# Moving the reassembly of h behind x's low part in an expert loop, with two sets of hT and a longer distance at the end

### What is the reference?

```python
def _moe_ref(x, ...):                       # x 1536 x 512, 8 experts, F = 1024
    noisy_logits = x @ w_gate + log1p(exp(x @ w_noise)) * noise
    top2 = the two best experts of a token; top2_w = their softmax
    for e in range(E):
        for k in range(2):
            mask = top2[:, k] == e
            h = np.maximum(x[mask] @ w1[e], 0.0)
            out[mask] += top2_w[mask, k, None] * (h @ w2[e])

def _moe2_ref(x, w_in, w_out):              # d_ff 2048
    h = x @ w_in
    return np.maximum(0.01 * h, h) @ w_out
```

### What does the change do?

Each engine's order inside a tile is changed, and the unrolled end with it.

- `hT_hi`/`hT_lo` exist twice, taken in turn by even and odd tiles (before, the second set served the end only), and the transposed planes land in two buffers in turn.
- In the loop VectorE now does: copy of y(t-3), `halve(t)`, x's low part for t+1, `join(t-1)`, hT's low parts for t-1. ScalarE: store of y(t-3), `halve(t)`, x's high part, `join(t-1)`, hT's high parts, which now wait for the second product of tile t-3 instead of t-2.
- Distance two is kept to the end, and the order there is first(30), second(28), transpose of h(30), second(29), second(30). ScalarE copies the last three y's out.
- The sums of the first four token tiles move from GpSimd to VectorE, behind its work on the expert tiles.

```diff
-NEAR = TILES - 4
+LOOPED = BY_PE + 2
 # SyncE, transposing the planes
-                    if t > BY_PE:
-                        sp.wait_ge(joined[part], t - BY_PE)
-                    sp.dma_start_transpose(hT_halves[:, part]...
+                    if t >= BY_PE + 2:
+                        sp.wait_ge(joined[part], t - BY_PE - 1)
+                    sp.dma_start_transpose(hT_halves_of[t % 2][:, part]...
 # GpSimd
-                if i == TW:
-                    for m in range(TW):
-                        combine_early(m)
 # ScalarE
+            def hT_of_row(t, odd):
+                act.wait_ge(tiles_done, t)
+                act.wait_ge(joined[0], t - BY_PE + 1)
+                for part in range(2):
+                    nc.scalar.activation(half_of(hT_of[odd][0], part), h_row[...], ACT.Relu).then_inc(hT_hi_ready, 1)
+            def y_out(t, bank):
+                act.wait_ge(tiles_done, t + 2)
+                act.wait_ge(y_stored, 16 * t)
+                nc.scalar.copy(y_row[:], bank).then_inc(y_ready, 1)
-            def tile(t):
+            def tile(t, odd):
                 halve(t)
                 xT_out(t + 1)
-                act.wait_ge(tiles_done, t)
-                hT_of_row(t - 1, 0)
-                hT_of_row(t - 1, 1)
-                store_row(t - 2)
-                join(t)
+                join(t - 1, 1 - odd)
+                hT_of_row(t - 1, 1 - odd)
...
+                    store_row(t - 3)
+                    tile(t, (LOOPED + i) % 2)
...
             h_out(TILES - 1, last_h_row)
-            hT_of_bank(BY_PE, last_hT_hi)
+            join(TILES - 2, TILES % 2)
+            hT_of_row(TILES - 2, TILES % 2)
+            y_out(TILES - 3, y_bank)
+            hT_of_bank(TILES - 1, BY_PE)
+            y_out(TILES - 2, last_y_bank)
+            y_out(TILES - 1, y_bank)
 # VectorE
-            def tile(t):
+            def tile(t, odd):
                 halve(t)
                 xT_out(t + 1)
-                y_out(t - 2)
-                hT_of_row(t - 1, 0)
-                hT_of_row(t - 1, 1)
-                join(t)
+                join(t - 1, 1 - odd)
+                hT_of_row(t - 1, 1 - odd)
...
+                    y_out(t - 3)
+                    tile(t, (LOOPED + i) % 2)
...
+            y_out(TILES - 5)
+            tile(TILES - 2, TILES % 2)
+            y_out(TILES - 4)
+            join(TILES - 2, TILES % 2)
+            hT_of_row(TILES - 2, TILES % 2)
+            hT_of_bank(TILES - 1)
...
+            for m in range(TW):
+                combine(0, m)
             for m in range(TW):
                 f_xT_out(0, m, 0)
 # TensorE
-            second_of(TILES - 2, older, free_after=TILES - 3, between=lambda: turn_h(BY_PE, last_h_row))
-            second_of(TILES - 1, newer, free_after=NEAR - 1, bank=last_y_bank, hi=last_hT_hi, lo=last_hT_lo)
+            second_of(TILES - 3, (TILES - 3) % 2, before_last, free_after=TILES - 4)
+            turn_h(BY_PE, last_h_row)
+            second_of(TILES - 2, TILES % 2, old, bank=last_y_bank)
+            second_of(TILES - 1, (TILES - 1) % 2, newer, free_after=TILES - 3)
```

More of the change, by code:

```diff
@@ L181, in build @@
             x_first = sb("x_first", [P, FIRST, DM], where=room)
-            last_h_row = x_first[:, 0:F // DM, :].rearrange("p r d -> p (r d)")
+            last_h_row = x_ring[:, 4:4 + F // DM, :].rearrange("p r d -> p (r d)")
             xT_hi = sb("xT_hi", [P, KD, P], F32R, where=room)
@@ L187, in build @@
             hT_lo = sb("hT_lo", [P, KF, P], F32R, where=room)
-            last_hT_hi = sb("last_hT_hi", [P, KF, P], F32R, where=room)
-            last_hT_lo = sb("last_hT_lo", [P, KF, P], F32R, where=room)
+            odd_hT_hi = sb("odd_hT_hi", [P, KF, P], F32R, where=room)
+            odd_hT_lo = sb("odd_hT_lo", [P, KF, P], F32R, where=room)
+            hT_of = [(hT_hi, hT_lo), (odd_hT_hi, odd_hT_lo)]
             h_halves = sb("h_halves", [P, 2, 2, BANK], U16, where=room)
             y_row = sb("y_row", [P, DM], where=room)
-            hT_halves = sb("hT_halves", [P, 2, 2, BANK], U16, where=room)
+            even_hT_halves = sb("even_hT_halves", [P, 2, 2, BANK], U16, where=room)
+            odd_hT_halves = x_first[:, 0:F // DM, :].rearrange("p r d -> p (r d)").bitcast(U16).rearrange("p (b half f) -> p b half f", b=2, half=2)
+            hT_halves_of = [even_hT_halves, odd_hT_halves]
         with ExitStack() as room:
@@ L244, in build @@
         first_picked = [sem(f"first_picked{i}") for i in range(TW)]; picked = [sem(f"picked{i}") for i in range(2)]
-        first_term = sem("first_term"); pool_term = sem("pool_term"); spare_filled = sem("spare_filled"); combined = sem("combined")
+        first_term = sem("first_term"); spare_filled = sem("spare_filled"); combined = sem("combined")
         f_x_turned = sem("f_x_turned"); f_xT_hi_ready = sem("f_xT_hi_ready"); f_xT_lo_ready = sem("f_xT_lo_ready")
@@ L443, in turn_halves @@
                     sp.wait_ge(halved[part], t - BY_PE + 1)
-                    if t > BY_PE:
-                        sp.wait_ge(joined[part], t - BY_PE)
-                    sp.dma_start_transpose(hT_halves[:, part].rearrange("p a (c m) -> p (a c) m", m=P), h_halves[:, part].rearrange("p a f -> p (a f)")).then_inc(halves_turned[part], 16)
+                    if t >= BY_PE + 2:
+                        sp.wait_ge(joined[part], t - BY_PE - 1)
+                    sp.dma_start_transpose(hT_halves_of[t % 2][:, part].rearrange("p a (c m) -> p (a c) m", m=P), h_halves[:, part].rearrange("p a f -> p (a f)")).then_inc(halves_turned[part], 16)
             for t in range(FIRST, FIRST + RING):
@@ L462, in _ @@
                 turn_halves(t)
-            for t in range(TILES - 2, TILES):
+            for t in range(TILES - 3, TILES):
                 sp.wait_ge(y_ready, t + 1)
@@ L852, in h_out, with hT_of_bank @@
                 nc.scalar.activation(to, h_bank[:], ACT.Relu).then_inc(h_ready, 1)
-            def hT_of_bank(turned_before, to=hT_hi):
+            def hT_of_bank(t, turned_before):
                 act.wait_ge(h_turned, turned_before + 1)
                 for part in range(2):
-                    nc.scalar.copy(half_of(to, part), hT_bank[:, part * BANK:(part + 1) * BANK]).then_inc(hT_hi_ready, 1)
+                    nc.scalar.copy(half_of(hT_of[t % 2][0], part), hT_bank[:, part * BANK:(part + 1) * BANK]).then_inc(hT_hi_ready, 1)
             def halve(t):
@@ L864, in halve, with join @@
                 nc.scalar.copy(h_halves[:, 0], bank_words[:, 0]).then_inc(halved[0], 1)
-            def join(t):
+            def join(t, odd):
                 act.wait_ge(halves_turned[1], 16 * (t - BY_PE + 1))
                 act.wait_ge(hT_lo_ready, t * 2)
-                nc.scalar.copy(row_words[:, 1], hT_halves[:, 1]).then_inc(joined[1], 1)
+                nc.scalar.copy(row_words[:, 1], hT_halves_of[odd][:, 1]).then_inc(joined[1], 1)
                 act.wait_ge(joined[1], t - BY_PE + 1)
[L873 to L877, removed]
+            def hT_of_row(t, odd):
+                act.wait_ge(tiles_done, t)
+                act.wait_ge(joined[0], t - BY_PE + 1)
+                for part in range(2):
+                    nc.scalar.activation(half_of(hT_of[odd][0], part), h_row[:, part * BANK:(part + 1) * BANK], ACT.Relu).then_inc(hT_hi_ready, 1)
+            def y_out(t, bank):
+                act.wait_ge(tiles_done, t + 2)
+                act.wait_ge(y_stored, 16 * t)
+                nc.scalar.copy(y_row[:], bank).then_inc(y_ready, 1)
             def store_row(t):
@@ L910, in _ @@
                 xT_out(t + 1)
-                hT_of_bank(t)
+                hT_of_bank(t, t)
                 if t == 1:
@@ L917, in _ @@
             xT_out(BY_PE + 1)
[L918 to L922, removed]
-            h_out(TILES - 1, last_h_row)
-            hT_of_bank(BY_PE, last_hT_hi)
+            tile(BY_PE + 1, (BY_PE + 1) % 2)
+            with act.Fori(0, (TILES - 2 - LOOPED) // 2) as j:
+                for i in range(2):
+                    t = j * 2 + (LOOPED + i)
+                    store_row(t - 3)
+                    tile(t, (LOOPED + i) % 2)
+            store_row(TILES - 5)
+            tile(TILES - 2, TILES % 2)
+            store_row(TILES - 4)
+            h_out(TILES - 1, last_h_row)
+            join(TILES - 2, TILES % 2)
[4 more added lines that the diff above has]
+            y_out(TILES - 1, y_bank)
             def xT_part(i, m, par):
@@ L1180, in lo_part, with y_out @@
                 return nc.vector.tensor_tensor(dst[:].rearrange("p c m -> p (c m)"), src, hi[:].rearrange("p c m -> p (c m)").bitcast(F32), ALU.subtract)
-            def y_out(t, first=False, bank=y_bank):
+            def y_out(t, first=False):
                 dve.wait_ge(tiles_done, t + 2)
@@ L1185, in y_out, with hT_of_bank @@
                     dve.wait_ge(y_stored, 16 * t)
-                nc.vector.tensor_copy(y_row[:], bank).then_inc(y_ready, 1)
-            def hT_of_bank(t, to=hT_lo, hi=hT_hi):
```

(61 more changed lines are left out.)

### What did one profiled run look like?

One profiled execution on the slowest core, in us unless ns is written; L12 is line 12 of the kernel. 1 busy time (PEld: TensorE's weight loads), 2 busy tenths in 40 slices (PEclk: granted clock), 3 DMA queues, 4 the chain that ended last, 5 costly groups with the idle time before them and its releaser, 6 DMA issues.

```text
span 765.3 us, 13129 instructions
## 1 busy us (share of the span) xinstructions
PE 735.7 (96%) x4307; PEld 597.5 (78%) x4308; DVE 411.2 (54%) x660; ACT 267.1 (35%) x440; POOL 375.8 (49%) x318
## 2 busy tenths in 40 slices
PE   8899999999999989989989899999999999999998
PEld 7677667877877778777877788888888888888886
DVE  5777562125677975777757964355443234342223
ACT  4787842213242333332333233253222222222221
POOL 8598736499999884937929943800110000000000
PEclk9999999999999999999999999999999999999999
DMA  9998836978787765745857844370211010010001
GB/s 182 237 252 244 260 121 220 374 262 219 201 239 200 219 180 148 201 142 145 225 176 192 216 117 125 98 260 1 56 30 55 27 28 27 0 55 0 1 1 55
DMA packets 129081, 110.77 MB, mean 145 GB/s; under 512 B 97800, under 2 KB 101040, under 8 KB 129008
## 3 DMA queue, kind: packets, MB, share of 16 engines
q1 hardware_dynamic: 110864, 58.45, 29.3%
q0 software_dynamic: 12464, 43.79, 19.2%
q10 hardware_dynamic: 5712, 7.99, 3.2%
HBM read 75.24 MB, written 23.59 MB: 129 GB/s over the span
## 4 chain that ended last, share of the span: by engine, by line
PE 78%; DVE 8%; DMA 7%; issue 4%; ACT 1%; POOL 1%; SPq 0%; ACTq 0%; DVEq 0%; POOLq 0%
PE p L1592 32%; PE p L1720 6%; PE p L1722 6%; PE p L1721 6%; PE p L1735 6%; PE p L1737 6%; PE p L1736 6%; DVE h_row L1204 4%; DMA x_ring<-x_tokens,token_of 3%; DMA x_by_tile<-x_ring 2%; PE p L1392 2%; PE p L1381 2%; PE p L1412 2%; PE p L1577 1%; DMA x_row<-x_by_tile 1%
## 5 line engine op out<-in xcount | busy, mean ns | idle before, releaser
L604 POOL TENSOR_TENSOR w_lo<-stage,w_hi 128x1024 fp32r<-128x1024 f32 x56 | 135.9, 2426 | 1.6
L1592 PE MATMUL p<-w_hi,xT_hi 128*128 x240 | 96.4, 402 | 14.2 <-DVE xT_lo L1180 12.9
L1209 DVE SCALAR_TENSOR_TENSOR hT_lo<-h_row,hT_hi 128x512 fp32r<-128x512 f32 x48 | 106.8, 2260 | 3.8 <-ACT hT_hi L877 3.8
L1275 DVE SCALAR_TENSOR_TENSOR f_h<-p,f_h 128x512 f32<-128x512 f32 x48 | 33.2, 691 | 119.9 <-ACT f_h L936 119.9
L1592 PE MATMUL p<-w_lo,xT_hi 128*128 x240 | 94.9, 395 | 0.0
L705 POOL DMA_INDIRECT y_pick<-y_by_tile,slots x20 | 19.5, 973 | 153.6 <-PE p L1707 129.1
L1592 PE MATMUL p<-w_hi,xT_lo 128*128 x240 | 94.8, 395 | 0.0
L1592 PE MATMUL p<-w_hi,hT_hi 128*128 x232 | 93.7, 404 | 0.0
L1592 PE MATMUL p<-w_lo,hT_hi 128*128 x232 | 90.7, 391 | 0.0
L1592 PE MATMUL p<-w_hi,hT_lo 128*128 x232 | 90.6, 390 | 0.0
L597 POOL TENSOR_SCALAR w_hi<-stage 128x1024 fp32r<-128x1024 f32 x56 | 59.6, 1065 | 55.3 <-PE p L1592 52.8
(11 more groups left out here) (252 smaller groups left out, 1316.6 us busy)
## 6 DMA issues: line engine op xcount, KB each, us to landing
stage<-in_moe_w POOLq DMA_DIRECT2D x48, 512.0 KB, 4.6
w_land<-in_moe_w SPq DMA_DIRECT2D x16, 512.0 KB, 6.1
y_by_tile<-y_row ACTq DMA_DIRECT2D x29, 256.0 KB, 4.0
x_by_tile<-x_ring SPq DMA_DIRECT2D x28, 256.0 KB, 5.1
x_row<-x_by_tile SPq DMA_DIRECT2D x28, 256.0 KB, 3.9
x_tokens<-x_out SPq DMA_DIRECT2D x12, 256.0 KB, 5.7
v_win<-in_v SPq DMA_DIRECT2D x6, 384.0 KB, 6.2
out<-f_y SPq DMA_DIRECT2D x9, 256.0 KB, 2.0
```

The costliest lines, as they stand in the source:

```text
L604: pool.tensor_tensor(w_lo[:, par, cols], stage[:, c % STAGES, :], w_hi[:, par, cols].bitcast(F32), ALU.subtract).then_inc(lo_split, 1)
L1209: nc.vector.scalar_tensor_tensor(out=half_of(to, part), in0=h_row[:, part * BANK:(part + 1) * BANK], scalar=0.0, in1=half_of(hi, part).bit ...
L1592: last = nc.tensor.matmul(bank, a, w, start=(c == 0 and i == 0), stop=(c == left_hi.shape[1] - 1 and i == 2))
```

### How long did it take before?

| what | value |
|---|---|
| median of three runs | 766.98 us |
| profiled execution, its own time | 767.0 us |
| its span | 765.3 us |
| mean granted TensorE clock | 0.996 |
| TensorE busy | 735.7 us, 96% |
| VectorE busy | 411.2 us, 54% |
| ScalarE busy | 267.1 us, 35% |
| GpSimd busy | 375.8 us, 49% |

### Faster or slower?

New time over old: 1.0111, so slower.

The changed kernel takes 776.64 us (median of eight runs, 771.34 to 781.08) against 767.56 us for the kernel before (eight runs, 763.99 to 775.78): a ratio of 1.0111, with a 95% interval of 1.0072 to 1.0151. It is slower, by little but clear of the noise. The ratio is that of the means, without the kernel before's run of 775.78 us, which counts as a slow state. The profiled execution was the fastest of the eight, 771.34 us, with a span of 769.6 us.

What follows compares the result with a forecast made beforehand. The prediction took TensorE to bound the expert tiles, except for 12.4 us of waits for x's low part. It summed 767.0 - 6 + 0.4 to 761.4 us and predicted 761.0 us, range 754 to 768.

Steps and rivals of the forecast that it cites:

- The wait for x's low part would nearly vanish: Expert tiles: TensorE's 12.4 us in nine waits nearly vanish, as x's low part goes ahead of join and hT.
- Half of the 12.4 us would be gained: Expert tiles: minus 6 us counted, since late tiles can stall at the second product instead of at x's low part.
- a shift in phase: Expert tiles: weight splits released at a second product's end no longer meet hT's start; no size of its own.
- A late tile would take VectorE 13.4 us: Late tile: join and hT (10.9 us), y's copy, halving and x's low part make 13.4 us against TensorE's 11.4.
- The strongest way to the other side: Late tiles stall the second product 2.8 us instead of 2.0, ten tiles, no phase shift: about 775 us; slower chance 0.08.
- Hand-over plus 0.4 us: Hand-over to dense layers: ScalarE copies y(30) before the first tokens' xT, adding 0.4 us to a 0.8 us wait.
- The sums on VectorE would be ready: Before the dense layers: gathers, begun some 24 us ahead, would begin about 18 us ahead, so sums should be ready.
- No stall at the end: End of the expert tiles: the distance there was already without stalls; no time added or gained.

### Why was the prediction wrong?

The forecast was 761.0 us, slightly faster; the kernel became 1.1% slower. The main cause: the change put VectorE's copy of y behind hT's low parts, and TensorE's second product may not begin, not even its first half, before that copy has freed the one PSUM bank of y. In tiles in which GpSimd's weight splits hold VectorE off, TensorE then waits: 17.5 us in eleven waits, where the kernel before waited 12.4 us in nine for x's low part. With y in two banks and nothing else altered, the kernel took 764.32 us; with the copy ahead of hT's low parts and one bank, 763.48 us; with both and the store moved, 754.97 us. The kernel before took 769.15 us beside the first two of these and 768.26 us beside the third.

- **The wait for x's low part would nearly vanish.** Right: no wait for it is left from 180 to 505 us.
- **Half of the 12.4 us would be gained, since late tiles could stall at the second product instead.** This step failed. The stall was named, but priced at half of the old one, by hope of a shift in phase. All of it came back and more: five waits of 2.26 to 2.79 us and six of 0.40 to 1.09. The shift did come, and VectorE's joins and hT's low parts from 190 to 450 us fell from 154.2 us (65 instructions) to 127.9 (62), but this did not shorten the waits. From 267 us on two late tiles in a row remain for every expert, and the copy stands last in each.
- **A late tile would take VectorE 13.4 us.** Mis-sized: 14.3 us from copy to copy, since two waits for ScalarE came into the turn, 1.12 us for x's high part (ScalarE stood at the store of the late y first) and 0.78 us between join and hT. With the store moved behind x's high part, so that the first wait is gone, the kernel took 774.64 us, which can't be told from 776.64: in the tile looked at the join then waited for GpSimd's next pause. So the sum of durations was the wrong measure under a split; pauses count.
- **The condition that was not priced.** hT's low parts are made in two halves, and the second product can start on the first. A copy awaited ahead of both takes that overlap away. With two banks TensorE did the first half meanwhile, and waited 0.33 us at the second where it had waited 2.26. But the overlap was not all gain: in that tile it then lost 2.37 us ahead of the next first product, and from 180 to 505 us its waits in the trace were 13.3 us, against 19.1 with one bank.
- **The strongest way to the other side, about 775 us by stalls of 2.8 us instead of 2.0, came nearest**: the large waits had 2.5 us on average, and the median was 776.64 us. That its time fits so well is in part luck: it took ten tiles at 2.0 us where the kernel before had nine waits of 1.4 on average, and only five waits were large; the traced waits rose by 5.1 us and not by 8. It deserved more than a chance of 0.08, since the sum said that a late tile exceeds TensorE's 11.4 us in either order.
- **Hand-over plus 0.4 us.** Not seen: ScalarE did copy the last y first, but TensorE's wait is 0.8 us in both. **The sums on VectorE would be ready**: right, done at 493.2 us, some 4 us before the first tokens are turned. **No stall at the end**: right. The sum of the forecast gave 761.4 us, and 761.0 was said; nothing stands between the two.
- **The clock.** Not in the forecast. A wait of 2.48 us was followed by a stretch at 1.2 GHz that cost 1.8 us (48 products in 12.76 us instead of 10.95). The mean granted clock of the changed kernel's runs was 0.985 to 0.996, and 0.995 to 1.0 where the waits were gone.

That GpSimd holds VectorE off was an inference from long rows in the forecast, and the runs bear it out: with the splits cut to 64 of 1024 columns TensorE has no wait for y's copy in the changed kernel (2.2 us for x's low part stay) and none for x's low part in the kernel before, and the two take 754.06 and 755.21 us. The Trainium skill, "SBUF — State Buffer", section "SBUF: two separate sides", says that VectorE and GpSimd share a port pair as an exclusive lock, held for a whole instruction. The traces agree: in the changed kernel a join takes 0.75 us alone and up to 3.72 us under a split, while copies of y out of PSUM stay at 0.68.

What stays open: how the 9 us between the medians part into waits and lower clock, since only one execution of each kernel was traced, and that one was the fastest of the changed kernel's. Between the two traced ones the waits of TensorE over the expert tiles from 180 us on differ by 5.4 us (17.5 and 1.6 against 12.4 and 1.3) and the spans by 4.3 us, with two stretches at 1.2 GHz in each.

### What carries over to other kernels?

Where an engine frees a buffer that the bottleneck awaits, put the freeing ahead of the engine's slow work, or give the bottleneck a second buffer: a cheap copy can cost as much as all that stands before it in its engine's order. Moving a late engine's work behind one wait only moves the wait, if the engine's turn stays longer than the bottleneck's; add up the whole turn, waits for other engines included. And when two engines exclude each other, count the openings that the other one leaves, not the durations.

### What did the runs show of the hardware?

- VectorE was not let in between two GpSimd operations that follow each other at once, in the tile looked at in the changed kernel: a join ready at 319.70 stayed out while one ended and the next began (320.63 to 320.66), and was done at 322.29, while GpSimd issued a transfer.
- With y in two banks, TensorE waited in the middle of a second product and paid again at the next tile: only half a product stood behind the wait, its sequencer was still reading the tile's tables (four loads of 0.30 to 0.89 us, 328.7 to 332.1 us), and the first product came at 332.70, 2.0 us after its operand was there.
- Waits of 1.99 and 2.21 us in the kernel before, and of 2.48 and 2.56 us in the changed kernel, were each followed by a stretch at 1.2 GHz; waits of 2.26, 2.52 and 2.79 us in the changed kernel were not.
